# Turning token rows and hidden rows of the expert tiles on VectorE and through DRAM, with the weight splits moved to ScalarE and GpSimd

## The edit

For tiles 2 to 24, GpSimd gathers all tiles ahead, ScalarE's queue writes them to DRAM in sorted order, and SyncE's queue loads them back with 32-row blocks placed so that one VectorE transpose of 32x32 blocks completes the turn. h is turned by blocks out of PSUM, written to DRAM by four transfers and loaded back by one, and VectorE then makes both parts. VectorE also empties the down product. The high parts of the weights of turns 2 to 7 are made by ScalarE, the low parts by GpSimd. Experts 2 to 7 take their turns in an order made from their token counts in the first half of the slots (small and large ones alternate); the weight loads, now on ScalarE's queue, look up the expert of a turn. TensorE's loop is `tile_up(t + 2)`, `tile_down(t)`. The first weights of the last stage are prepared by GpSimd and ScalarE. Its core:

```diff
+            def load_rows(t):
+                sp.wait_ge(spread[t % SLOTS_X], 16 * ((t - 2) // SLOTS_X + 1))
+                if t >= 3:
+                    sp.wait_ge(x_turned, t - 2)
+                rows = x_sorted[t * P:(t + 1) * P, :].rearrange("(i b) (q n) -> q b i n", i=4, q=4)
+                for q in range(4):
+                    sp.dma_start(x_quad[QD * q:QD * (q + 1), :, :], rows[q, :, :, :]).then_inc(x_loaded, 16)
+            def shuffle(t):
+                sp.wait_ge(h_turned, 2 * t + 2)
+                if t:
+                    sp.wait_ge(h_loaded, 16 * t)
+                for i in range(4):
+                    src = h_quad[QD * i:QD * (i + 1), :, :, :].rearrange("p q h n -> p q (h n)")
+                    sp.dma_start(h_cols.rearrange("(q a) (i n) -> i a q n", a=QD, i=4)[i, :, :, :], src).then_inc(h_crossed, 16)
+                sp.wait_ge(h_crossed, 64 * (t + 1))
+                if t:
+                    sp.wait_ge(h_lo_done, 2 * t)
+                sp.dma_start(h_turn[:].rearrange("p i n -> p (i n)"), h_cols).then_inc(h_loaded, 16)
+            def store_tile(t):
+                sp.wait_ge(y_moved, t + 1)
+                if t:
+                    sp.wait_ge(y_stored, 16 * t)
+                else:
+                    sp.wait_ge(gate_ready, 1)
+                o = sp.value_load(tab_o[0:1, t:t + 1], min_val=0, max_val=N)
+                sp.dma_start(y_sorted[ds(o, P), :], y[t % 2][:, :]).then_inc(y_stored, 16)
+            load_rows(2)
+            shuffle(0)
+            load_rows(3)
+            shuffle(1)
+            for t in range(T_MAX):
+                if t:
+                    store_tile(t - 1)
+                if t + 4 < T_MAX:
+                    load_rows(t + 4)
+                if t + 2 < T_MAX:
+                    shuffle(t + 2)
...
+            def order_experts():
+                key, other = few
+                tsr, tsc = nc.gpsimd.tensor_tensor, nc.gpsimd.tensor_scalar
+                pool.wait_ge(order_ready, 1)
+                step(tsc(key, key, 2.0 * E, None, ALU.mult))
+                step(tsr(key, key, rev[:, 2:E], ALU.add))
+                step(tsr(smaller, key.unsqueeze(2).to_broadcast([P, E - 2, E - 2]),
+                         key.unsqueeze(1).to_broadcast([P, E - 2, E - 2]), ALU.subtract))
+                step(tsc(smaller, smaller, 0.0, None, ALU.is_gt))
+                half = (E - 2) // 2
+                step(tsr(smaller[:, :, 0:half], smaller[:, :, 0:half], smaller[:, :, half:2 * half], ALU.add))
+                step(tsr(key, smaller[:, :, 0], smaller[:, :, 1], ALU.add))
+                step(tsr(key, key, smaller[:, :, 2], ALU.add))
+                step(tsc(other, key, 4.0, -float(E + 1), ALU.mult, ALU.add))
...
+            def low_half(n, place, half, skipped):
+                for k in range(HALF):
+                    c = half * HALF + k
+                    hi, lo = CH * place + c, CH * (1 - place) + c
+                    pool.wait_ge(hi_act, CH * n - skipped + k + 1)
+                    nc.gpsimd.tensor_tensor(w_lo[:, lo, :], ahead[:, c, :], w_hi[:, hi, :].bitcast(F32),
+                                            ALU.subtract).then_inc(split_half[half], 1)
+            def early_weight(j):
+                r = u_raw[j % U_SLOTS]
+                pool.wait_ge(u_loaded[j % U_SLOTS], 32 * (j // U_SLOTS + 1))
+                def add(to, a, b, op):
+                    nc.gpsimd.tensor_tensor(r[:, to, :], r[:, a, :], r[:, b, :], op).then_inc(sums, 1)
+                add(S1, A21, A22, ALU.add)
+                add(S3, A11, A21, ALU.subtract)
+                pool.wait_ge(sums, 4 * j + 1)
+                add(S2, S1, A11, ALU.subtract)
+                pool.wait_ge(sums, 4 * j + 3)
+                add(S4, A12, S2, ALU.subtract)
+                pool.wait_ge(u_hi, j + 1)
+                src = r[:, A22:S4 + 1, :].rearrange("p l n -> p (l n)")
+                to = up_place(j)
+                nc.gpsimd.tensor_tensor(to[:, 1, :], src, to[:, 0, :].bitcast(F32), ALU.subtract).then_inc(u_lo, 1)
...
-            def tile(t, par, up=True, load=True, down=True, i=0, beside=None, between=None):
-                if up:
+            def tile(t, par):
+                tile_up(t + 2, par, expert_of(t + 2))
+                tile_down(t, par, expert_of(t))
-            tile(T_MAX - 3, 0, i=(T_MAX - 3) // 2)
-            tile(T_MAX - 2, 1, load=False, beside=first_groups, between=lambda: hidden_transpose(T_MAX - 1, (0,)))
-            last_tile()
+            tile(T_MAX - 3, 0)
+            groups(0, 4)
+            tile_down(T_MAX - 2, 1, expert_of(T_MAX - 2))
+            groups(4, 8)
+            tile_down(T_MAX - 1, 0, expert_of(T_MAX - 1))
...
-            def hidden(t, half):
-                act.wait_ge(h_done, 2 * t + half + 1)
-                nc.scalar.activation(h[:, half * BANK:(half + 1) * BANK], bank[:, ps_h[half], :], ACT.Relu).then_inc(h_moved, 1)
-            def hidden_T(t, half):
-                act.wait_ge(hT_done, 2 * t + half + 1)
-                src = bank[:, ps_ht[half], :].rearrange("p (c t) -> p c t", t=P)
-                fs = slice(half * (KF // 2), (half + 1) * (KF // 2))
-                nc.scalar.copy(h_raw[:, fs, :], src)
-                nc.scalar.copy(h_hi[:, fs, :], src).then_inc(h_hi_done, 1)
+            def high_half(n, place, half, pending=None, more=True):
+                tiles_but_one = act.value_load(tab_c[0:1, ds(n - 2, 1)], min_val=0, max_val=T_MAX - 1)
+                for k in range(HALF):
+                    c = half * HALF + k
+                    if k == HALF - 1:
+                        if half:
+                            act.wait_ge(tile_done, tiles_but_one + 1)
+                        else:
+                            act.wait_ge(h_done, 2 * tiles_but_one + 2)
+                    else:
+                        act.wait_ge(down_read if half else up_read, (HALF - 1) * tiles_but_one + k + 1)
+                    act.wait_ge(ahead_loaded[c], 16 * n)
+                    nc.scalar.copy(w_hi[:, CH * place + c, :], ahead[:, c, :]).then_inc(hi_act, 1)
+                    if k == 0 and pending is not None:
+                        load_ahead(*pending)
+                    if k and more:
+                        load_ahead(n + 1, c - 1)
+            def load_ahead(n, c):
+                e = act.value_load(tab_w[0:1, ds(n, 1)], min_val=0, max_val=E - 1)
+                act.wait_ge(split_half[c // HALF], (n - 1) * HALF + c % HALF + 1)
+                src = expert_chunk(e, c)
+                act.dma_start(ahead[:, c, :].rearrange("p (a n) -> p a n", n=src.shape[2]), src).then_inc(ahead_loaded[c], 16)
...
+            def turn_rows(t):
+                par = t % 2
+                dve.wait_ge(x_loaded, 64 * (t - 1))
+                dve.wait_ge(xt_lo_done, t)
+                nc.vector.transpose(x_turn[:].rearrange(lanes, b=QD),
+                                    x_quad[:].rearrange("p i (a k) -> p k i a", a=QD)).then_inc(x_turned, 1)
+                dve.wait_ge(x_turned, t - 1)
+                if t >= 2:
+                    dve.wait_ge(h_done, 2 * (t - 2) + 2)
+                nc.vector.tensor_copy(x_hi[par][:], x_turn[:]).then_inc(xt_hi_done, 1)
+                dve.wait_ge(xt_hi_done, t + 1)
+                nc.vector.tensor_tensor(x_lo[par][:], x_turn[:], x_hi[par][:].bitcast(F32), ALU.subtract).then_inc(xt_lo_done, 1)
+            def turn_hidden(t):
+                for half in range(2):
+                    dve.wait_ge(h_done, 2 * t + half + 1)
+                    if t:
+                        dve.wait_ge(h_crossed, 64 * t)
+                    nc.vector.transpose(h_quad[:, :, half, :].rearrange("p q (k b) -> p k q b", b=QD),
+                                        bank[:, ps_h[half], :].rearrange("p (k q a) -> p k q a", q=4, a=QD)).then_inc(h_turned, 1)
+            def split_hidden(t):
+                if t == 0:
+                    for done in spread:
+                        dve.wait_ge(done, 16)
+                dve.wait_ge(h_loaded, 16 * (t + 1))
+                if t:
+                    dve.wait_ge(tile_done, t)
+                for half in range(2):
+                    fs = slice(half * (KF // 2), (half + 1) * (KF // 2))
+                    src = h_turn[:, :, half * P:(half + 1) * P].rearrange("p i (k b) -> p k i b", b=QD)
+                    hi, lo = h_hi[:, fs, :].rearrange(lanes, b=QD), h_lo[:, fs, :].rearrange(lanes, b=QD)
+                    nc.vector.tensor_scalar(hi, src, 0.0, None, ALU.max).then_inc(h_hi_done, 1)
+                    dve.wait_ge(h_hi_done, 2 * t + half + 1)
+                    for i in range(4):
+                        last = nc.vector.scalar_tensor_tensor(lo[:, :, i, :], src[:, :, i, :], 0.0, hi[:, :, i, :].bitcast(F32),
+                                                              ALU.max, ALU.subtract)
+                    last.then_inc(h_lo_done, 1)
+            def move_tile(t):
+                dve.wait_ge(tile_done, t + 1)
```

(132 more changed lines are left out.)

300 lines of the change are left out of this document (106 added, 194 removed).

## What the kernel has to compute

```python
def _moe_ref(x, w_gate, w_output_gate, w1, w2):      # N, D, E, F = 2304, 512, 8, 1024
    logits = x @ w_gate
    e_idx = np.argmax(logits, axis=1)
    ...                                              # gate_w: softmax weight of the chosen expert; eom: sigmoid
    for e in range(E):
        mask = e_idx == e
        h = np.maximum(x[mask] @ w1[e], 0.0)
        ye = h @ w2[e]
        out[mask] = gate_w[mask, None] * eom[mask, e, None] * ye
    return out

def _moe2_ref(x, w_in, w_out):                       # d_ff = 2048
    h = x @ w_in
    g = h * (1.0 / (1.0 + np.exp(-h)))
    return g @ w_out
```

## Baseline

| | before |
|---|---|
| time, median of 3 | 885.64 us |
| span of the profiled execution | 883.5 us |
| TensorE (PE) busy | 866.3 us, 98% |
| VectorE (DVE) busy | 559.8 us, 63% |
| ScalarE (ACT) busy | 433.4 us, 49% |
| GpSimd (POOL) busy | 297.7 us, 34% |
| transfers | 122.04 MB, mean 138 GB/s |

### Its profile

The page is one execution under the profiler, slowest core; times in us unless marked ns, Lnnn a source line. Parts: engine busy times, 40 slices in busy tenths (PEclk is TensorE's granted clock), DMA queues, the critical chain, the costliest instruction groups (busy, mean ns, idle before and its releaser), DMA issues.

```text
span 883.5 us, 20242 instructions
## 1 busy us (share of the span) xinstructions
PE 866.3 (98%) x7394; PEld 784.7 (89%) x7395; DVE 559.8 (63%) x837; ACT 433.4 (49%) x793; POOL 297.7 (34%) x264
## 2 busy tenths in 40 slices
PE   7999999979999999999999999999999999999997
PEld 5888888878888888888888899999999999999997
DVE  4777777798704799930470145642668998778882
ACT  5666666543433444334434557655666743333430
POOL 5687776624434555544452210000000011111111
PEclk9999999989999999999999999999999999999999
DMA  5555555316713578561111047745467644444421
GB/s 163 149 163 155 157 163 155 116 47 215 244 49 113 179 254 261 166 173 48 65 48 36 13 116 183 191 121 141 115 195 206 191 150 138 134 130 121 141 73 48
DMA packets 126679, 122.04 MB, mean 138 GB/s; under 512 B 35040, under 2 KB 101728, under 8 KB 126624
## 3 DMA queue, kind: packets, MB, share of 16 engines
q1 hardware_dynamic: 119088, 103.15, 40.0%
q0 software_dynamic: 3504, 11.28, 3.9%
q10 hardware_dynamic: 4032, 6.86, 2.1%
HBM read 86.39 MB, written 34.88 MB: 137 GB/s over the span
## 4 chain that ended last, share of the span: by engine, by line
PE 94%; DVE 2%; SPq 1%; POOL 1%; DMA 1%; issue 0%; ACT 0%; POOLq 0%; DVEq 0%
PE bank L731 24%; PE bank L729 24%; PE bank L730 24%; PE bank L806 4%; PE bank L745 4%; PE bank L759 3%; PE bank L964 3%; PE bank L724 2%; PE bank L786 1%; PE bank L934 1%; PE bank L1003 1%; PE bank L779 1%; PE bank L908 1%; PE bank L768 1%; PE bank L762 1%
## 5 line engine op out<-in xcount | busy, mean ns | idle before, releaser
L712 POOL DMA_INDIRECT out<-temps,ids x18 | 25.1, 1395 | 323.8 <-DVE temps L1653 321.3
L684 POOL TENSOR_TENSOR h_lo<-h_raw,h_hi 128x512 fp32r<-128x512 f32 x49 | 76.7, 1585 | 126.4 <-ACT h_hi L1221 126.4
L729 PE MATMUL bank<-ops,place 128*128 128x384 f32 (+1 forms) x357 | 119.1, 334 | 0.0
L731 PE MATMUL bank<-ops,place 128*128 128x384 f32 (+1 forms) x357 | 118.3, 331 | 0.0
L730 PE MATMUL bank<-ops,place 128*128 128x384 f32 (+1 forms) x357 | 118.3, 331 | 0.0
L1715 DVE TENSOR_TENSOR temps<-temps,bank 128x384 f32<-128x384 f32 x72 | 39.7, 553 | 73.9 <-PE bank L731 73.8
L729 PE MATMUL bank<-place,ops 128*128 128x256 f32 x294 | 83.2, 283 | 0.0
L730 PE MATMUL bank<-place,ops 128*128 128x256 f32 x294 | 83.2, 283 | 0.0
L731 PE MATMUL bank<-place,ops 128*128 128x256 f32 x294 | 83.2, 283 | 0.0
L1624 DVE CAST w_hi<-ahead 128x1024 fp32r<-128x1024 f32 x48 | 52.3, 1091 | 45.2 <-PE bank L731 45.0
L729 PE MATMUL bank<-w_hi,h_hi 128*128 x200 | 80.4, 402 | 0.2 <-issue 0.2
(11 more groups left out here) (251 smaller groups left out, 2160.1 us busy)
## 6 DMA issues: line engine op xcount, KB each, us to landing
ahead<-in_moe_w SPq DMA_DIRECT2D x56, 512.0 KB, 4.6
h_rows<-temps SPq DMA_DIRECT2D x96, 192.0 KB, 2.5
w_raw<-h_rows SPq DMA_DIRECT2D x17, 512.0 KB, 3.8
y_sorted<-y ACTq DMA_DIRECT2D x25, 256.5 KB, 3.0
raw<-h_rows SPq DMA_DIRECT2D x10, 512.0 KB, 3.7
tail<-h_rows SPq DMA_DIRECT2D x9, 512.0 KB, 3.7
qk<-in_k SPq DMA_DIRECT2D x16, 256.0 KB, 4.5
vs<-in_v SPq DMA_DIRECT2D x16, 256.0 KB, 2.9
```

Of the source, the lines that this page charges most:

```text
L684: nc.gpsimd.tensor_tensor(h_lo[:, fs, :], h_raw[:, fs, :], h_hi[:, fs, :].bitcast(F32), ALU.subtract).then_inc(h_lo_done, 1)
L729: mm(o, left_hi, right_hi, start=first, stop=False, skip_group_check=shared)
L731: return mm(o, left_lo, right_hi, start=False, stop=last, skip_group_check=shared)
```

## Timing with the edit

Run time went up by 5.8%.

The kernel after takes 938.48 us (median of 4 runs, 931.43 to 941.92), the kernel before in the same job 885.91 us. The ratio is 1.0584, 95% interval 1.0559 to 1.0609: slower by 5.8%. The profiled execution has a span of 929.7 us, 46.2 us more than before.

A forecast was written before the change was run, and what follows sets the result against it. TensorE was taken to bound the kernel in the expert stage: 885.6 us, less 31.9 us of turns taken from it, plus 3 us for waits, ordering and handover, gives 857 us, with a range of 851 to 874 us.

The forecast's parts named there:

- 31.9 us of turns that TensorE no longer makes: Expert stage, TensorE: 25 tiles x 0.87 us of turning h plus 23 x 0.44 us of turning rows taken away.
- 3 us for everything that would newly wait: Allowance of 3 us for transfer waits, ordering the experts before the routing tables, and the handover to the last stage.
- the forecast had 11.04: Expert stage: TensorE's period for one tile falls from about 12.35 us to about 11.04 us.
- even at 9 us it fits: Expert stage, VectorE: its added work a tile, even at 9 us, fits into the 11.04 us period.
- a forecast 6.0: VectorE's added work per tile: three turns, four copies at 0.55 us each and three subtractions at 0.72 us, 6.0 us.
- whether GpSimd could keep up with the weights: GpSimd's low parts cost 3.2 us a chunk, 3 us behind per expert; double buffer and expert order should cover it.
- Its rival on the slower side: VectorE, two DRAM transfers and VectorE again become the period, 13.0 us a tile, kernel 902 us; slower given 0.08.
- the trip of h through DRAM has some 16 us: Expert stage: down product comes one and a half tiles after the up product ends, leaving h's trip some 16 us.
- 1.3 MB a tile: Transfers: h and rows add about 1.3 MB a tile to weight loads at 0.76 to 0.78 of the engines' time.

## Looking back

### Why the prediction was wrong

The forecast was 857 us, faster by 3%: the 885.6 us of the kernel before, less 31.9 us of turns that TensorE no longer makes, plus 3 us for everything that would newly wait. The kernel takes 938.48 us, slower by 5.8%. 81 us are missing. The 31.9 us were right, the 3 us were not: the loss is waits of TensorE, and the slower clock that follows them.

**What TensorE does less was right.** The turns of h (0.87 us a tile) and of rows (0.44 us) are gone, a forecast 31.9 us of TensorE's time. When GpSimd is idle and the transfers are light, from 525 us on, TensorE is busy 15.00 of 15 us and a tile takes 10.9 us; the forecast had 11.04. With VectorE's sources in PSUM, two DRAM buffers for h and only an eighth of the weight loads of experts 2 to 7, TensorE was busy 30.1 us less than in the kernel before and the kernel took 864.46 us.

**The step that failed first: "even at 9 us it fits".** VectorE's work a tile was summed from durations of copies and subtractions, as if each ran at its own speed whatever GpSimd did. Where GpSimd is idle that sum was near: 7.0 us a tile, against a forecast 6.0. But the change puts on GpSimd 48 subtractions of 128x1024 (2.49 us each), and on VectorE, beside them, nine subtractions a tile with both operands in SBUF (eight of 128x128, one of 128x512) and three fast copies between SBUF tiles. Such an instruction waits until GpSimd ends one of its own: four subtractions of h took 9.43 us beside a busy GpSimd and 0.90 us without. Nor was 11.04 us the room to fit into. The two parts of h have one buffer each, so VectorE can make them only between one down product and the next, while TensorE makes one up product: 24 products of 0.23 us, 5.5 us. Unheld they took 2.6 us, held 19.7 us (from 296.01 to 315.72 us in the trace). TensorE waited 42.5 us for them. This is the main cause. With VectorE's sources moved to PSUM, so that no copy or subtraction of a tile has two operands in SBUF or runs as a fast copy between SBUF tiles, and all the work kept, the kernel took 892.11 us, 46.4 us less. Leaving out GpSimd's low parts instead gave 898.57 us; with GpSimd's instructions cut into four, nothing left out, it took 899.53 us; once the sources were in PSUM and h had two DRAM buffers, leaving the low parts out gave nothing (890.32 against 889.27 us). The forecast asked whether GpSimd could keep up with the weights, and it could (2.49 us a chunk, where the forecast had 3.2); it did not ask what GpSimd does to VectorE. Its rival on the slower side, that the round of VectorE and the two transfers of h becomes the period at 13.0 us a tile, gave 902 us. That is what the first tiles do (12.9 us), but it is too small as a whole and does not have this mechanism, which is more than half of the loss.

**The step that failed second: "the trip of h through DRAM has some 16 us", and 3 us for all waits.** The 16 us of room were there: the loop leaves two tiles between an up product and its down product, the last half tile of which goes to the parts. The trip got slower and its round became the period. The forecast set 1.3 MB a tile beside the weight loads, which ran at a share of 0.76 to 0.78 with 228 to 252 GB/s, and did not add them up. From these rows full engines move some 310 GB/s (240 / 0.77, an estimate), and 1.3 MB in 11.04 us are 118 GB/s more: 358 together. It was 1.5 MB a tile in fact (160.39 against 122.04 MB in all), as the rows are written too. In the first tiles the share is 1.00 at 319 to 325 GB/s, a crossing of h takes 4 to 7 us and its load 5 to 9 us, each waits for the one before, and the period is 12.9 us on average. With VectorE's sources in PSUM and two DRAM buffers, keeping only an eighth of the weight loads took the kernel from 889.27 to 864.46 us, so the weight loads beside h and the rows were worth 24.8 us. Doubling the DRAM buffer, so that crossings and loads overlap, gave 7.5 us alone and 2.8 us with VectorE's sources in PSUM (not clear of noise): it is the load on the engines more than the order. Sending h in 16 small transfers from SBUF to SBUF halved its bytes, and the kernel took 960.75 us: issuing them took 10.0 us a tile, and TensorE waited 72.5 us for the turned h.

**The clock adds to both.** After a long wait TensorE's products took 0.43 us instead of 0.23 us for some microseconds, and the granted clock was 0.91 on average from 285 to 510 us (185 us busy), where it was 1.00 before. (1 - 0.91) x 185 is 17 us, and the same for the tiles before 285 us (0.92, 68 us busy) gives 5 us; this is an estimate and was not isolated in a run. It agrees with TensorE's totals: the same 7102 instructions took 857.9 us in the kernel after and 836.2 us where both causes were reduced, 21.7 us less. The clock's part is contained in the 46.4 and the 24.8 us, not added to them.

**Not causes.** TensorE did not wait for split weights in the kernel after, and its start of the expert stage is 204.6 us against 203.7 us: ordering the experts before the tables costs at most 1 us.

**What stays open.** With both causes reduced 7.5 us remain above the forecast. Most lie before 285 us, where TensorE waits 7.5 us for h. All rows are gathered and stored to DRAM there at once, but that this is the reason was not tested; a kernel that spreads the gathers over the stage was not tried. Why the expert stage of an execution varies by some microseconds from run to run was not looked into.

**What pays.** With h turned on TensorE, its parts made by VectorE out of PSUM, the rows still turned by transfers and VectorE (into PSUM) and the weights split by ScalarE and GpSimd, the kernel takes 881.23 us, 0.9964 of before (0.9948 to 0.9980). That is 8 us less than with h through two DRAM buffers and the same sources in PSUM (889.27 us): turning h by transfers costs 1.05 MB and two landings a tile to save 0.87 us.

### What to carry to other kernels

Before work is moved between VectorE and GpSimd, count on VectorE the instructions with two SBUF operands or a fast copy between SBUF tiles, and price each at the length of one GpSimd instruction, not at its own; a source in PSUM takes it out of the way at 0.69 instead of 0.42 us for a copy of 128x512. Compare the sum with the time in which the buffer is free for it, here half a tile, not with the period. Before a turn is moved from TensorE to transfers, add its bytes to the share that the transfer engines have in the busiest stretch, not to the mean over the span. 14.97 of 15 us busy with 8 instructions is waiting, so read counts beside busy times.

### What was not expected of the hardware

VectorE's held instructions show as busy, not as idle: 9.43 us for four 128x128 subtractions, with no wait in the views. Cutting GpSimd's instructions to 256 columns let most of VectorE's in (466 ns on average instead of 551), but in the profiled execution, the slowest of six, one fast copy of 128x512 stayed held for 21.55 us, through some thirty instructions of GpSimd that followed each other without a gap. It is an exception: in the kernel after a copy took 0.41 us at 305.82 us, amid a row of twelve instructions of GpSimd, and later copies beside the cut ones took 0.85 to 0.96 us. The Trainium skill ("SBUF — State Buffer", section "Who interferes with whom") says that the one that issues first gets the pair for one whole instruction; the trace shows that a fast copy can lose many times in a row, while each subtraction there took about as long as one instruction of GpSimd (0.74 and 0.78 us). Small transfers between 32-row parts of SBUF took 0.63 us each to issue, with full and with thin weight loads, against 0.43 to 0.46 us for most of the four stores to DRAM.
